# Batch sums of slots weighed on VectorE, and the w_in blocks of the first gated group rounded a step after their products

**Profile.** How to read it: one execution, slowest core, us unless ns; L and a number is a source line. 1 busy time by engine, 2 the same in 40 slices (tenths; PEclk the granted TensorE clock), 3 DMA queues, 4 the chain that set the end, 5 groups by cost and what they waited for, 6 DMA issues and landing times.

```text
span 830.1 us, 14600 instructions
## 1 busy us (share of the span) xinstructions
PE 778.3 (94%) x5205; PEld 581.4 (70%) x5205; DVE 554.2 (67%) x892; ACT 482.7 (58%) x1009; POOL 460.0 (55%) x373
## 2 busy tenths in 40 slices
PE   5899999999999999999999989898769999999996
PEld 3777776777768777677777766532447888888885
DVE  7687878878888788887887845321447455545542
ACT  3677676776767767777677653111445545445452
POOL 2577677676776767767677672000336444444442
PEclk9999999999999999999999999799699999999999
DMA  2212324233242332423424117399600101011011
GB/s 74 85 52 87 90 84 139 83 124 104 80 134 91 107 121 77 138 91 92 137 77 131 43 52 268 128 355 387 221 0 1 39 2 39 13 26 38 0 39 38
DMA packets 47006, 80.63 MB, mean 97 GB/s; under 512 B 9948, under 2 KB 15964, under 8 KB 46940
## 3 DMA queue, kind: packets, MB, share of 16 engines
q1 hardware_dynamic: 46940, 79.77, 30.4%
HBM read 74.89 MB, written 4.79 MB: 96 GB/s over the span
## 4 chain that ended last, share of the span: by engine, by line
PE 47%; POOL 37%; issue 6%; ACT 4%; DVE 3%; DMA 2%; POOLq 0%; SPq 0%; DVEq 0%; ACTq 0%
POOL p_sum L400 32%; PE ps L730 8%; PE ps L729 8%; PE ps L728 8%; POOL p_sum L397 5%; PE ps L485 4%; PE ps L531 3%; ACT probs L788 3%; PE ps L505 2%; PE ps L507 2%; PE ps L718 2%; PE ps L647 2%; DMA w_in<-in_moe_w_in 2%; PE ps L671 1%; PE ps L587 1%
## 5 line engine op out<-in xcount | busy, mean ns | idle before, releaser
L400 POOL TENSOR_TENSOR p_sum<-p_sum,probs 128x576 f32<-128x576 f32 x192 | 272.1, 1417 | 23.3 <-ACT probs L788 0.2
L1036 DVE TENSOR_REDUCE mx<-ps 128x2 f32<-128x768 f32 (+2 forms) x256 | 216.4, 895 | 23.5 <-PE ps L485 23.2
L788 ACT ACTIVATE probs<-ps 128x576 f32<-128x576 f32 x288 | 185.4, 645 | 37.8 <-PE ps L507 36.7
L505 PE MATMUL ps<-q_rows,k_rows 128*128 128x288 f32 x576 | 172.4, 315 | 0.8 <-ACT probs L788 0.8
L434 POOL TENSOR_TENSOR g_lo<-g_buf,g_hi 128x384 fp32r<-128x384 f32 x96 | 100.1, 1043 | 124.8 <-ACT g_hi L946 124.8
L507 PE MATMUL ps<-q_ext,k_ext 128*128 128x288 f32 x576 | 161.9, 296 | 0.0
L521 PE MATMUL ps<-probs,v_sb 128*64 128x288 f32 x1152 | 146.8, 409 | 1.4 <-ACT probs L788 1.4
L485 PE MATMUL ps<-k_rows,q_rows 128*128 128x384 f32 (+1 forms) x480 | 134.5, 358 | 6.1 <-DVE q_ext L1019 2.9
L505 PEld LDWEIGHTS ps<-q_rows,k_rows 128*128 128x128 f32 x576 | 109.2, 190 | 23.4 <-ACT probs L788 19.8
L521 PEld LDWEIGHTS ps<-probs,v_sb 128*64 128x64 f32 x1152 | 79.9, 137 | 56.1 <-ACT probs L788 1.9
L1223 DVE SCALAR_TENSOR_TENSOR v_buf<-u_buf 128x384 f32<-128x384 f32 x96 | 59.6, 620 | 84.5 <-ACT u_buf L939 83.7
(11 more groups left out here) (167 smaller groups left out, 904.6 us busy)
## 6 DMA issues: line engine op xcount, KB each, us to landing
pre<-in_moe_w SPq DMA_DIRECT2D x47, 512.0 KB, 4.6
k_raw<-in_k SPq DMA_DIRECT2D x32, 288.0 KB, 4.0
v_sb<-in_v SPq DMA_DIRECT2D x32, 288.0 KB, 2.8
q_raw<-in_q SPq DMA_DIRECT2D x32, 256.0 KB, 3.8
from_x<-in_moe_w SPq DMA_DIRECT2D x9, 512.0 KB, 4.5
out<-o_stage SPq DMA_DIRECT2D x36, 128.0 KB, 2.3
p_inv<-inv_dram SPq DMA_DIRECT2D x62, 72.0 KB, 2.6
staged<-in_moe_w SPq DMA_DIRECT2D x8, 512.0 KB, 5.8
```

Source lines behind the costliest of these rows:

```text
L400: nc.gpsimd.tensor_tensor(total, total, probs[u][:, :], ALU.add).then_inc(probs_added, 1)
L505: pe.matmul(ps[:, b0 + h, 0:HALF], k_rows[n % 2][:, P * u:P * u + P], q_rows[n % 2][:, cols], start=True, stop=False)
L788: nc.scalar.activation(probs[u][:, :].rearrange("p (h c) -> p h c", h=2), ps[:, b0:b0 + 2, 0:HALF], ACT.Exp, scale=SCORE_SCALE).then_inc(e ...
L1036: nc.vector.tensor_reduce(mx[0:w, 2 * j:2 * j + len(chunks)], ps[0:w, b:b + len(chunks), 0:CH], AX.X, ALU.max).then_inc(max_free, 1)
```

**Old kernel.**

- time, median of 3 runs: 831.06 us (829.5 to 832.11)
- profiled execution, its own time: 831.92 us
- its span: 830.1 us
- PE busy: 778.3 us (94%)
- DVE busy: 554.2 us (67%)
- ACT busy: 482.7 us (58%)
- POOL busy: 460.0 us (55%)

**Task.**

```python
# attention, batch 4, heads 8, sequence 1152, head size 64 -> x of (2304, 512)
logits = x @ phi                                # 32 slots: 8 experts x 4
d = np.exp(logits - logits.max(0)); d /= d.sum(0) + 1e-09
slot_input = d.T @ x                            # (32, 512): a sum over all tokens
for e in range(8):
    slot_out[e] = np.maximum(slot_input[e] @ w1[e], 0.0) @ w2[e]
c = np.exp(logits - logits.max(1)); c /= c.sum(1) + 1e-09
x = c @ slot_out
h = x @ w_in                                    # w_in: 512 x 2048
g = np.where(h >= 1, h, np.where(h <= -1, 0.0, (h + 1) ** 2 / 4))
out = g @ w_out                                 # w_out: 2048 x 512
```

**Change tried.**

- The four batches' sums are weighed with `w_exp` and added by VectorE into `s_all`, the last of them read from PSUM instead of from a copy by ScalarE; TensorE then adds the partial sums of `s_all` in four products instead of sixteen.
- In the first group block 1 of `w_in` goes through `w_add` before `hidden(0, 0)`, in a PSUM bank of its own, and block 2 through `w_part` and `w_add` before the first `project`. ScalarE's and VectorE's work on the blocks and on w_out is placed anew, and w_in blocks 2 and 3 are loaded earlier.

```diff
@@ load order
             load_w_in(0)
             load_w_in(1)
-            for i in range(NF // 2):
+            load_w_in(2)
+            load_w_out(0)
+            load_w_in(3)
+            for i in range(1, NF // 2):
                 load_w_out(i)
-                if i in (1, 3):
-                    load_w_in(2 + i // 2)
@@ TensorE
             pe.wait_ge(fold_w_ready, 1)
-            pe.wait_ge(s_copied, B)
             for t in range(KD):
-                for b in range(B):
-                    mm = pe.matmul(ps[:, 6, 3 * P + SLOTS * t:3 * P + SLOTS * t + SLOTS], s_sb[:, b, P * t:P * t + P],
-                                   w_fold[:, b, :], start=(b == 0), stop=(b == B - 1))
+                mm = pe.matmul(ps[:, 6, 3 * P + SLOTS * t:3 * P + SLOTS * t + SLOTS], s_all[:, P * t:P * t + P],
+                               w_fold[:, :], start=True, stop=True)
...
             def w_add(n):
                 pe.wait_ge(w_part_copied, n + 1)
-                if n > 0:
-                    pe.wait_ge(ws_ready, n)
-                pe.matmul(ps[:, 7, :], fold[:, :], p_part[n % 2][:, :], start=True, stop=True).then_inc(ws_full, 1)
+                if n > 1:
+                    pe.wait_ge(ws_ready, n - 1)
+                pe.matmul(ps[:, sum_bank(n), :], fold[:, :], p_part[n % 2][:, :], start=True, stop=True).then_inc(ws_full, 1)
...
+                    if f == 0:
+                        pe.wait_ge(ws_ready, 2)
                     project(0, 0, f)
-                    if f in (1, 5):
-                        w_part(2 + f // 4)
-                    if f in (2, 6):
-                        w_add(2 + f // 4)
+                    if f == 1:
+                        w_part(3)
+                    if f == 4:
+                        w_add(3)
...
             w_add(0)
+            w_add(1)
             pe.wait_ge(ws_ready, 1)
-            for f in range(LEAD):
-                hidden(0, f)
-            w_add(1)
+            hidden(0, 0)
+            hidden(0, 1)
+            w_part(2)
+            hidden(0, 2)
+            w_add(2)
             first_group()
@@ ScalarE
-            copy_slot_sums(B - 1)
...
             high_w_stack(0)
-            high_w_out(0)
-            high_w_out(1)
+            high_w_stack(1)
...
                 half_step(NF * grp, 0)
                 if isinstance(grp, int) and grp == 0:
-                    high_w_stack(1)
+                    high_w_out(0)
...
                     if isinstance(grp, int) and grp == 0:
-                        if f + 2 < NF:
-                            high_w_out(f + 2)
-                        if f in (2, 6):
-                            copy_w_part(2 + f // 4)
-                        if f in (3, 7):
+                        if f == 0:
+                            copy_w_part(2)
+                        if f + 1 < NF:
+                            high_w_out(f + 1)
+                        if f in (1, 7):
                             high_w_stack(2 + f // 4)
+                        if f == 4:
+                            copy_w_part(3)
@@ VectorE
+            dve.wait_ge(s_copied, B - 1)
+            done(nc.vector.tensor_scalar(s_all[:, :], s_sb[:, 0, :], w_exp[:, 0:1], None, ALU.mult))
+            for b in range(1, B):
+                if b == B - 1:
+                    dve.wait_ge(s_full, B)
+                part = s_sb[:, b, :] if b < B - 1 else ps[:, 4, :]
+                done(nc.vector.scalar_tensor_tensor(out=s_all[:, :], in0=part, scalar=w_exp[:, b:b + 1], in1=s_all[:, :],
+                                                    op0=ALU.mult, op1=ALU.add))
             dve.wait_ge(den_full, 1)
...
-            for b in range(B):
-                last = nc.vector.tensor_scalar(w_fold[:, b, :], sum_ident[:, :], w_exp[:, b:b + 1], e_inv[:, :],
-                                               ALU.mult, ALU.mult)
-            last.then_inc(fold_w_ready, 1)
+            nc.vector.tensor_scalar(w_fold[:, :], sum_ident[:, :], e_inv[:, :], None, ALU.mult).then_inc(fold_w_ready, 1)
...
             low_w_stack(0)
-            low_w_out(1)
             for f in range(2 * NF):
                 gate(f, f % NF)
-                if f in (0, 3, 7):
-                    low_w_stack(1 + f // 3)
-                if f % 2 == 1 and f + 2 < NF:
-                    low_w_out(f + 2)
+                if f in (0, 2, 8):
+                    low_w_stack(1 + (f + 3) // 5)
+                if f % 2 == 0 and f < NF:
+                    low_w_out(f + 1)
```

More of the change, by code:

```diff
@@ L98, in soft_moe_chain @@
     e_nat = at("e_nat", [P, 2 * P], 61696)
-    w_fold = at("w_fold", [P, B, SLOTS], 62720)
+    w_fold = at("w_fold", [P, SLOTS], 62720)
+    s_all = at("s_all", [P, DM], 63232)
     si_m = at("si_m", [P, KD, MW], 66560)
@@ L228, in wait_piece, with sum_bank @@
             eng.wait_ge(piece_loaded[place_of(p)], 16 if p < PLACES else 32)
+        def sum_bank(n):
+            return 4 if n == 1 else 7
         def logits_bank(b):
@@ L925, in high_w_stack @@
                 act.wait_ge(ws_full, n + 1)
-                nc.scalar.activation(w_stack[:, BANK * n:BANK * n + BANK], ps[:, 7, :], ACT.Copy).then_inc(ws_rounded, 1)
+                nc.scalar.activation(w_stack[:, BANK * n:BANK * n + BANK], ps[:, sum_bank(n), :], ACT.Copy).then_inc(ws_rounded, 1)
             copy_w_part(0)
@@ L1209, in low_w_stack @@
                 dst = w_stack[D:P, BANK * n:BANK * n + BANK]
-                nc.vector.tensor_tensor(dst, ps[D:P, 7, :], dst.bitcast(F32), ALU.subtract).then_inc(ws_ready, 1)
+                nc.vector.tensor_tensor(dst, ps[D:P, sum_bank(n), :], dst.bitcast(F32), ALU.subtract).then_inc(ws_ready, 1)
             def low_w_out(t):
```

**Effect.** New time over old: 0.9843, so faster.

The changed kernel takes 817.78 us (median of 6 runs, 816.21 to 819.48) against 831.03 us before (6 runs, 829.5 to 832.11): ratio 0.9843, 95% interval 0.9826 to 0.986, so about 13 us or 1.6% faster. The forecast was 818.5 us. The spans of the two profiled executions are 830.1 and 815.5 us, 14.6 apart.

A forecast was written before the change was run, and what follows sets the result against it. Two stages were taken to matter: slot sums before the experts (about 3.6 us saved) and waits and half clock in the first gated group (about 9.5 us). Together 13 us, so 818.5 us, 8 times in 10 between 813.5 and 824.5.

The forecast's parts named there:

- Slot sums: Slot sums before the experts: expert products start about 3.6 us earlier, and the whole transfer stream ends that much earlier.
- The waits behind the gate: First gated group: TensorE idles 3.20 us behind the gate, twice; 2 x 3.2 us of idling taken off.
- The clock: First gated group: TensorE's clock falls after the waits; about 1.7 us of half clock taken off.
- The start of the group: First gate comes after one more sum at half clock: 0.5 us put back.
- The step that failed: GpSimd and VectorE waiting for the same step's w_out block: some 2 us a pair, 16 us lost; slower: chance 0.03.
- products moved forward: First gated group: block 2 formed ahead of the group, where TensorE idles anyway: some 2 us taken off.

The follow-up runs named there:

- block 3 late: The kernel with w_out rounded two steps ahead, with block 3 of w_in alone put back to its steps of before the change: 815.7 us, ratio 0.9809.

**Why the prediction was right, and where steps of it missed.**

**The cause of the measured 13 us.** Two parts, which add up: with the slot sums alone changed the kernel was 3.3 us faster (ratio 0.996), with the first gated group alone 8.5 us (822.39 us, ratio 0.9897). The larger one comes from not rounding w_in's blocks right behind their products any more. Before, ScalarE rounded a block right behind its product, VectorE's remainder, a w_out block and the gate queued behind that, TensorE idled 3.2 us, and its clock fell to half for the next step; twice over. With the product, the sum and the rounding of a single block put back there, in a kernel otherwise free of waits in that stretch, the eight steps around it took 24.49 us instead of 19.98. The change also made a new wait, told below, without which it would have gained some 8 us more.

**Slot sums: right, a little small.** The forecast was that VectorE's four operations cost less than the twelve products they save, and that the 3.6 us reach the end because the experts' transfers are released by the first expert product. The stage was 4.2 us shorter in the changed trace: the matmuls took 4.8 us less (1.09 against 5.90), making `w_fold` (one operation instead of four) 0.7 less, and VectorE's sums (0.41 and three times 0.76 us) put them off by 1.3 us, where 0.8 were forecast. With that part alone the first `hidden` product and the end both came 4.0 us earlier than the work ahead of the stage explains. For the eight matmuls 1.5 us was put down; they took 1.09 us at the full 2.4 GHz in the changed kernel and 1.92 us at half clock in the one with the slot sums alone.

**The waits behind the gate: right.** 2 x 3.2 us were taken off, and no such wait is left.

**The clock: too small.** 1.7 us were taken off. The trace before has three slow steps in the group, of 4.02, 3.71 and 3.72 us from one `hidden` to the next, against about 2.25 for the steps at full clock: 4.7 us in all. In the changed kernel the clock is full from 580 us on and the first such step takes 2.34 us. The one late block put back brought the clock to 0.86 in its window. The Trainium skill, "TensorE: Matmul & The Clock Gate", "What's actually happening", says that "the default state is throttled, and activity releases the throttle"; the trace agrees, as the half clock follows each wait of 3.2 us.

**The start of the group: wrong sign.** 0.5 us were put back for a second sum at half clock ahead of the first gate. From the product of the second w_in block (`w_part`) to the first `hidden` took 5.36 us in both kernels, and from there to the fourth `hidden` 1.8 us less than before. TensorE's waits for the gate in that stretch were 1.74 and 2.60 us before; after, its waits were 0.95, 0.59 and 1.18 us. Block 1 no longer comes in between the gates; that this is the reason is not shown by a run of its own.

**The step that failed.** The sum let the rest of the group run as it did before, and set aside as the unlikely side the mechanism that did occur: GpSimd and VectorE wait for the w_out block of the same step. It was priced at 2 us for each pair of steps, and dismissed on their busy shares (7.07 and 5.57 of 10 us). In the changed kernel ScalarE rounds a w_out block only when the gate of that step is done; GpSimd, which waited up to 2.9 us for it, then writes its remainder (1.29 us) and those of two gates (2.44 us) in one burst; VectorE's next gate meets the last of these and ends only behind it (`v_buf` 1.38 us instead of 0.56), and ScalarE's next but one w_out block waits for that gate. This ring goes round in 5.84 us, once for two steps. A busy share says nothing of a ring of waits through three engines, each partly idle. Two plain steps take 4.48 us with w_out rounded two steps ahead, and TensorE is then busy 10.00 of 10 us: the ring costs 1.36 us a pair where TensorE has nothing else to do, less where it also has w_in's products, and 7.9 us over the sixteen steps from `hidden(0, 3)` to `hidden(1, 3)` (45.88 against 38.02 us). That one change of order brought the kernel to 808.68 us.

**So the total was right by compensation, which is luck.** In the group 6.4 us of waits, 4.7 of clock and 1.9 of products moved forward came off, 13 us. The start gave 1.8 more, and some 1.7 came from shorter waits that only the kernel before had. The new ring took 7.9 of them back: 8.7 us by the traces, where 9.5 were forecast. Moving the loads of w_in ahead plays no part: with the old load order the changed kernel took 817.01 us.

**What to carry to other kernels.**

When side work is woven into a pipelined loop, write down for each piece the step in which its input is made and the step in which its output is used, on every engine, and keep both a step or more apart. Here a block rounded right behind its product cost 4.5 us, though its first use was two steps off, because the gate queued behind the rounding. And bringing another kind of block (w_out) nearer to its use gave back 7.9 of the some 16.5 us that came off in the group. Don't dismiss a chain because its engines are busy only 45 to 80% of the time; add up one round of it from the rows and compare it with TensorE's step. A wait on TensorE has a second price, the half clock behind it: 1.5 us after 3.2 us here.

**What the runs showed of the hardware.**

- The clock can fall after the work has resumed, and not only in the gap. In the kernel before, behind a wait of 3.20 us, `hidden` at 622.20 still took 0.44 us and the next products 0.39 and 0.42, and only those from 622.95 on 0.6 us; with block 3 late the product behind a wait of 2.60 us took 0.46 us, and the slow step followed (3.79 us). Behind the other wait of 3.20 us `hidden`, at 606.33, took 0.69 us: there the clock had fallen in the gap. So a TensorE line that stands just behind a wait doesn't show what the wait cost.
- A VectorE operation of two SBUF inputs that starts beside a GpSimd instruction reading SBUF ended only behind that instruction: `v_buf` took 0.56 us alone and 1.38 us in every round of the ring. It ended 0.4 us behind the `g_lo` it had met, in the changed kernel (589.82 and 589.39) and in the one with w_out two steps ahead (602.35 and 601.94), there while GpSimd's next instruction ran. GpSimd pays too: in the kernel with w_out two steps ahead the same `g_lo` took 1.03 us in one step and 1.33 us in others.
- The same eight small matmuls took 1.09 us in the changed kernel and 1.92 us in the one with the slot sums alone, with the same instructions around them: in the changed kernel the granted clock was 1.00 until they ended and 0.50 from 531 us on, in the other it was already 0.59 in the us in which they began (529 to 530) and 0.50 in the next.
